# Unit transposes at a stage border, a reordered last product with its tiles copied and stored singly, and a moved table load

**Profile.** One profiled execution on the slowest core, in us unless ns is written; L12 is line 12 of the kernel. 1 busy time (PEld: TensorE's weight loads), 2 busy tenths in 40 slices (PEclk: granted clock), 3 DMA queues, 4 the chain that ended last, 5 costly groups with the idle time before them and its releaser, 6 DMA issues.

```text
span 1236.7 us, 25174 instructions
## 1 busy us (share of the span) xinstructions
PE 1190.2 (96%) x8085; PEld 1039.8 (84%) x8086; DVE 688.0 (56%) x1214; ACT 479.8 (39%) x965; POOL 478.3 (39%) x463
## 2 busy tenths in 40 slices
PE   4999999999999999999999999999999999999997
PEld 4777777787888999999999888888888888888886
DVE  7888988886525444544544445445445454454433
ACT  3666665565324433433333333332322323223211
POOL 8468777753573526174358462220020201100000
PEclk9999999999999999999999999999999999999999
DMA  6233343353477878687778864230030302101000
GB/s 227 72 110 121 125 134 104 104 172 117 173 225 225 233 223 247 200 257 233 237 234 266 240 222 152 58 103 27 26 77 26 103 26 54 49 26 52 26 1 26
DMA packets 109091, 164.78 MB, mean 133 GB/s; under 512 B 48336, under 2 KB 84944, under 8 KB 108496
## 3 DMA queue, kind: packets, MB, share of 16 engines
q1 hardware_dynamic: 97296, 115.68, 30.2%
q0 software_dynamic: 11712, 47.98, 12.4%
HBM read 107.45 MB, written 56.16 MB: 132 GB/s over the span
## 4 chain that ended last, share of the span: by engine, by line
PE 79%; POOL 5%; DMA 5%; issue 4%; DVE 3%; ACT 2%; SPq 1%; another core or an unknown queue 0%; DVEq 0%; ACTq 0%; POOLq 0%
PE pD L1991 14%; PE pD L2102 12%; PE pA L2102 12%; PE pA L2023 8%; PE pS L2023 8%; PE pA L2116 6%; PE pA L1800 5%; PE pX L2116 3%; PE pS L2116 3%; DMA hidP<-hid_rows 2%; DVE W L1285 1%; DMA hid_rows<-hid 1%; POOL qk L715 1%; DMA stage<-w 1%; POOL prods L731 1%
## 5 line engine op out<-in xcount | busy, mean ns | idle before, releaser
L1991 PE MATMUL pD<-we,xsH 128*128 x612 | 189.5, 391 | 0.1
L1800 PE MATMUL pA<-W 64*128 64x128 f32 (+3 forms) x1920 | 137.8, 284 | 17.1 <-DVE W L1285 11.6
L1733 DVE TENSOR_TENSOR gs<-pD,sig 128x512 f32<-128x512 f32 x72 | 49.8, 692 | 173.5 <-ACT sig L1216 145.1
L1800 PEld LDWEIGHTS pA<-W 64*128 64x128 f32 (+3 forms) x1920 | 113.5, 171 | 36.5 <-issue 17.7
L935 POOL DMA_INDIRECT pair<-y_sorted,y_row x40 | 39.2, 980 | 248.8 <-DMA z_rows<-pair 229.9
L1991 PEld LDWEIGHTS pD<-we,xsH 128*128 128x128 f32 x612 | 114.1, 188 | 22.3 <-issue 0.4
L1991 PE MATMUL pD<-we,xsL 128*128 x306 | 120.0, 392 | 0.0
L1216 ACT ACTIVATE sig<-pD 128x512 f32<-128x512 f32 x72 | 43.2, 600 | 196.6 <-PE pA L2102 193.0
L1285 DVE TENSOR_TENSOR W<-W,prods 128x512 f32<-128x512 f32 (+1 forms) x120 | 102.6, 861 | 21.3 <-PE pA L1800 16.9
L2023 PE MATMUL pA<-we,hidH 128*128 (+1 forms) x448 | 114.4, 336 | 0.0
L1465 DVE STREAM_TRANSPOSE pA<-hidP 128x512 f32<-128x512 f32 x98 | 64.6, 705 | 83.8 <-DMA hidP<-hid_rows 83.6
(11 more groups left out here) (288 smaller groups left out, 2731.1 us busy)
## 6 DMA issues: line engine op xcount, KB each, us to landing
hid_rows<-hid SPq DMA_DIRECT2D x49, 512.0 KB, 3.3
hidP<-hid_rows SPq DMA_DIRECT2D x196, 128.0 KB, 2.9
stage<-w POOLq DMA_DIRECT2D x48, 384.0 KB
qk<-qk_t SPq DMA_DIRECT2D x24, 512.0 KB, 3.7
y_sorted<-yo SPq DMA_DIRECT2D x53, 192.0 KB
xs<-x_sorted SPq DMA_DIRECT2D x200, 48.0 KB, 2.3
fT<-f_t SPq DMA_DIRECT2D x12, 512.0 KB, 5.0
vN<-v_n SPq DMA_DIRECT2D x24, 256.0 KB, 2.9
```

What stands on the lines that cost most here:

```text
L1733: dve.tensor_tensor(gs[:], pD[:, f % 2 * 512:f % 2 * 512 + TT], sig[f % 2][:], ALU.mult).then_inc(s_u, 1)
L1800: ins = pe.matmul(pA[par][keys, s, c * P:(c + 1) * P], both[r, 1, c, keys], both[r, 0, c], start=True, stop=True)
L1991: ins = pe.matmul(hidden_bank(t, h), (xsL if a else xsH)[t.par][:, k * P:(k + 1) * P], we[:, bass.ds(at + (b * WE + k * F + h * HF), HF)], ...
```

**Starting point.**

| what | before |
|---|---|
| median of 3 runs | 1229.58 us (1229.27 to 1231.06) |
| the profiled execution's own time | 1238.38 us |
| its span in the profile | 1236.7 us |
| mean granted TensorE clock | 0.997 |
| TensorE matmul busy | 1190.2 us, 96% of the span |
| VectorE busy | 688.0 us, 56% |
| ScalarE busy | 479.8 us, 39% |
| GpSimd busy | 478.3 us, 39% |
| TensorE's share of the chain that ended last | 79% |

**Task.**

```python
import numpy as np

def attn(q, k, v, f_logit):                      # (4, 8, 768, 48) each
    f = 1 / (1 + np.exp(-f_logit))
    state = np.zeros((B, H, D, D))
    for t in range(S):
        state = f[:, :, t, :, None] * state + np.einsum('bhd,bhe->bhde', k[:, :, t], v[:, :, t])
        y[:, :, t] = np.einsum('bhd,bhde->bhe', q[:, :, t], state)
    return y

def moe(x, w_gate, w_noise, noise, w1, w2):      # x (3072, 384), 8 experts, top 2
    noisy = x @ w_gate + np.log1p(np.exp(x @ w_noise)) * noise
    top2 = np.argpartition(-noisy, 2, axis=1)[:, :2]
    top2_w = softmax of the two chosen
    for e in range(E):
        for k in range(2):
            mask = top2[:, k] == e
            out[mask] += top2_w[mask, k, None] * (np.maximum(x[mask] @ w1[e], 0) @ w2[e])
    return out

def gated(x, w_gate, w_val, w_out, rms_g):       # (3072, 384) -> 1536 -> 384
    xn = x / np.sqrt(np.mean(x * x, axis=-1, keepdims=True) + 1e-06) * rms_g
    g = xn @ w_gate
    return (g / (1 + np.exp(-g)) * (xn @ w_val)) @ w_out

def reference(...):
    x = attn(...).transpose(0, 2, 1, 3).reshape(3072, 384)
    return gated(moe(x, ...), ...)
```

**Patch.** At the border TensorE makes 18 transposes of the identity into a part of bank `pD` that nobody reads, before the real transposes, and 6 more behind them. The wait for `s_last` stays ahead of them. ScalarE's load of the table for the root stands behind the high halves of the last slot instead of one slot earlier behind the copy of its rows. For the last block of the last wide tile the products are put in the order part, then bank, so the eight that need only `uH` come first. Each bank signals its own end; VectorE copies banks 0 and 2, ScalarE banks 1 and 3, and SyncE stores each quarter in a DMA of its own.

```diff
@@ -427,6 +427,9 @@
         s_ul = sem("s_ul")
         s_o = sem("s_o")
         s_fin = sem("s_fin")
+        s_end = sem("s_end")
+        s_fin_end = sem("s_fin_end")
+        s_out_end = sem("s_out_end")
 
         block = ctx.enter_context(nc.Block())
 
@@ -684,9 +687,16 @@
                 if (t + 1).before(NT2):
                     regroup(t + 1)
             wide_tiles(sp, wide)
-            store_tile(Tile(NT2 - 1, None, 2))
-            for s in s_out:
-                sp.wait_ge(s, 16 * (NT2 // 2))
+            t = NT2 - 1
+            for j in range(TS):
+                if j % 2:
+                    wait_alone(sp, s_fin_end, j // 2 + 1)
+                else:
+                    wait_alone(sp, s_fin, t * TS + j // 2 + 1)
+                sp.dma_start(out[t][:, j * DM:(j + 1) * DM], fin[t % 2][:, j]).then_inc(s_out_end, 16)
+            for n, s in enumerate(s_out):
+                sp.wait_ge(s, 16 * (NT2 // 2 - (n == t % 2)))
+            sp.wait_ge(s_out_end, 16 * TS)
 
         @block.gpsimd
         def _(pool):
@@ -1184,9 +1194,9 @@
                 if (t + 1).before(SLOTS):
                     for h in range(2):
                         high_h(t + 1, h)
+                if t.i is None and t.c == SLOTS - 2:
+                    act.preload_act_table_set("sqrt_and_others")
                 take_rows(t)
-                if t.i is None and t.c == SLOTS - 3:
-                    act.preload_act_table_set("sqrt_and_others")
             slots(act, slot)
 
 
@@ -1241,6 +1251,11 @@
                     sigmoid(t, f)
                     high_u(t, f)
             wide_tiles(act, wide)
+            t = Tile(NT2 - 1, None, 2)
+            for j in (1, 3):
+                act.wait_ge(s_end, j + 1)
+                act.wait_ge(s_out[t.par], t.over(2, 16))
+                act.copy(fin[t.par][:, j], out_bank(j)).then_inc(s_fin_end, 1)
 
         @block.vector
         def _(dve):
@@ -1770,7 +1785,11 @@
                     if f == 0 and t.c >= 1:
                         take_out(t - 1)
             wide_tiles(dve, wide)
-            take_out(Tile(NT2 - 1, None, 2))
+            t = Tile(NT2 - 1, None, 2)
+            for j in (0, 2):
+                dve.wait_ge(s_end, j + 1)
+                dve.wait_ge(s_out[t.par], t.over(2, 16))
+                dve.tensor_copy(fin[t.par][:, j], out_bank(j)).then_inc(s_fin, 1)
 
         @block.tensor
         def _(pe):
@@ -2104,11 +2123,26 @@
                                         start=n == 0, stop=n == len(order) - 1)
                 ins.then_inc(s_gv, 1)
 
+            def end_product(t, f, high, at):
+                for n, (a, b) in enumerate(PARTS):
+                    if a:
+                        pe.wait_ge(s_ul, t.times(F2C, f + 1))
+                    for j in range(TS):
+                        ins = pe.matmul(out_bank(j), (uL if a else uH)[f % 2][:, j * P:(j + 1) * P],
+                                        outL[:, f * DM:(f + 1) * DM] if b else high[:, at * DM:(at + 1) * DM],
+                                        start=False, stop=n == 2)
+                        if n == 2:
+                            ins.then_inc(s_end, 1)
+
             def last_product(t, f):
-                pe.wait_ge(s_ul, t.times(F2C, f + 1))
+                end = t.i is None and t.c == NT2 - 1 and f == F2C - 1
+                pe.wait_ge(s_uh if end else s_ul, t.times(F2C, f + 1))
                 if t.c == 0 and f % (F2C // THIRDS) == 0:
                     pe.wait_ge(s_last, 2 * THIRDS + f // (F2C // THIRDS) + 1)
                 high, at = (outHa, f) if f < OUT_A else (outHb, f - OUT_A)
+                if t.i is None and t.c == NT2 - 1 and f == F2C - 1:
+                    end_product(t, f, high, at)
+                    return
                 for j in range(TS):
                     if f == 0 and t.c >= 1:
                         pe.wait_ge(s_fin, t.times(TS, j - TS + 1))
@@ -2118,7 +2152,13 @@
                                         start=f + n == 0, stop=f == F2C - 1 and n == 2)
                 ins.then_inc(s_o, 1)
 
+            def run_on(n):
+
+                for _ in range(n):
+                    pe.transpose(pD[:, HF:HF + P], ident[:], ident[:])
+
             pe.wait_ge(s_last, 2 * THIRDS)
+            run_on(18)
             for k in range(KC):
                 for j in (0, 2, 1, 3):
                     if k == 0 and j < TS // 2:
@@ -2127,6 +2167,7 @@
                         pe.wait_ge(s_rms, TS + j)
                     ins = pe.transpose(first_bank(k)[:, j * P:(j + 1) * P], chunk(z_first[:, j], k), ident[:])
                 ins.then_inc(s_tz, 1)
+            run_on(6)
 
             def wide(t):
                 for f in range(F2C):
```

**Predicted.** TensorE was taken to bound the kernel at border and end, running without a gap between, so border savings arrive undiminished. Border 1.1 us plus end 2.2 us make 3.3 us: 1229.6 - 3.3 = 1226.3 us, range 1224.8 to 1228.4.

**Outcome.** Change in run time: -0.23%.

| what | before | after |
|---|---|---|
| median | 1229.71 us (1227.65 to 1235.39, 20 runs) | 1227.08 us (1224.31 to 1229.82, 20 runs) |
| ratio, 95% interval | | 0.9977 (0.9968 to 0.9986) |
| the profiled execution's own time | 1238.38 us | 1227.68 us |
| its span in the profile | 1236.7 us | 1226.0 us |

What follows compares the result with a forecast made beforehand.

Steps and rivals of the forecast that it cites:

- the 0.2% that the prediction gave a chance of 0.75: Whole kernel: faster by over 0.2% at chance 0.75, within 0.2% at 0.21, slower at 0.04.
- What the prediction feared most: Border and end: new instructions shift the code, engines wait for it, four stores land no sooner than one; 1232 us.
- 2.2 us forecast: End: earlier TensorE end, copies in pairs, last issue near 1231.6 instead of 1233.03, landing 0.8 us sooner; 2.2 us saved.
- one step had the wrong sign: End: eight products run before uH's low half is needed, so TensorE ends at 1230.2 instead of 1231.0.
- two sizes were off: End: last store issue starts near 1231.6 instead of 1233.03, and its bytes land about 0.8 us sooner after issue.
- this term of the sum: End: the last store carries a quarter of the bytes and lands about 0.8 us sooner after issue.
- 1.1 us forecast: Border: if the clock holds, an earlier last zH and faster gateH and gateL products together save 1.1 us.
- two terms: Border: last zH about 0.35 us earlier; last gateH product and three gateL products save 0.75 us.
- this term was too large: Border: transposes behind the fourth end sooner at full clock, so the last zH comes about 0.35 us earlier.
- The predicted 0.3 us delay: Border: 18 unit transposes last until about 773.8, delaying the first real ones 0.3 us; the fourth waits for ScalarE anyway.
- nothing forecast: Border: moving the table load brings high halves and sums up to 1 us forward, but the root stays behind the copy at 772.02.

Runs made afterwards that it cites:

- the border's parts alone: The 24 unit transposes and the moved table load put into the kernel before, its last product, copies and store kept; 1230.33 us against 1230.23 us, ratio 0.9994.

**Why the time fell by 2.6 us, and which steps of the prediction held.**

The kernel fell from 1229.71 to 1227.08 us, and 1226.3 us was predicted. The gain is 0.23%, with an interval of 0.14 to 0.32%: faster beyond the noise, but not beyond doubt over the 0.2% that the prediction gave a chance of 0.75. The main cause is the end of the kernel: from ScalarE's last cast of u's high half (uH) to the end of the span the trace has 9.44 us before and 7.02 us after, 2.42 us less. The second is the border of the last two stages, 0.84 us less in the two traces (17.10 to 16.26 us). Between them not a hundredth changed (448.18 us in both), so what is saved at the border arrives at the end, as predicted. The timed runs bear the first part out: the changed kernel without its unit transposes, which has the change at the end but not the clock's gain, ran at a ratio of 0.9982 (0.9973 to 0.9991) to the kernel before. What the prediction feared most, engines waiting at the new instructions, did not show: in no trace with them does TensorE pause at the border or at the end for a cause called "issue".

**The end: 2.2 us forecast, 2.42 us measured, but one step had the wrong sign and two sizes were off.** The prediction saw TensorE end 0.8 us sooner, because the eight products that need only the high half run first, and built the copies and the issues on that. This step failed. TensorE did start its last matmul 0.70 us sooner (2.71 us after uH's cast against 3.41). That did not bring the end forward. With the old bank order put back, and the four stores kept, the stretch took 6.78 us instead of 7.02.

In the old order the banks become ready one after another, and each of the four issues on SyncE starts just behind its own copy, the last 4.35 us after uH's cast. In the new order the banks become ready nearly together and the first of them 0.28 us later. All copies are done after 3.59 us, but the four issues then follow each other about 0.46 us apart, and the last starts after 4.52 us. So the issues are the chain in the new order only, and what TensorE had gained is lost in front of them. With one store for all the new order helps: 8.14 us without it, 7.35 with it.

What does bring the end forward are the copies and the stores. The copies of the change took the stretch from 9.44 to 8.14 us with the old order and one store (1.30 us). Four stores instead of one then took it to 6.78 us (1.36 us). The new order gave 0.24 us of that back. The change as it stands is the sum, 2.42 us.

The copies changed in two ways: each waits for its own bank instead of the last one, and they are spread over two engines. No run separates these. An estimate from the rows: in the old order the banks' copies start 2.28, 2.80, 3.32 and 3.85 us after uH's cast, 0.52 us apart, and the kernel before started its copies on VectorE alone 0.47 us apart. VectorE alone would so have kept up with the banks, and nearly all of the 1.30 us would be the wait for the own bank.

That the forecast of 2.2 us came close to 2.42 is in part luck. The last issue was to start 1.43 us sooner and started 1.25 us sooner (4.52 us after uH's cast against 5.77), and the bytes were to land 0.8 us sooner after it, which was too little.

**The store's size.** The prediction let a quarter of the bytes land 0.8 us sooner after the issue. The span ended 3.67 us after the start of the one store before, and 2.5 us after the start of the fourth one in the changed kernel, 1.2 us sooner; this term of the sum was too small. The Trainium skill, DMA: Bandwidth & Descriptors, "Anatomy of one DMA", gives about 2.0 us fixed and bytes at 436 GB/s for DMAs issued from GpSimd. An estimate by that page of the Trainium skill: 3.8 us for 786 KB and 2.45 us for 197 KB, 1.35 us apart. These stores are issued from SyncE, and the traces' 1.2 us is close to it.

**The border: 1.1 us forecast, 0.84 us measured.** That the unit transposes hold the clock is shown. With them the granted clock stays at 1.00 (2.4 GHz) throughout; in the same kernel without all 24 it falls to 0.50 (1.2 GHz) from the first real transposes on, after TensorE had been idle for 2.36 us, and from the root to valH, the first product of the value weights' high half, it takes 6.43 us instead of 5.78. All six traced kernels with them kept the clock at 1.00 there, and both without them lost it. What the six behind the real ones add to the 18 in front no run shows. The forecast had two terms. The products behind the last high half of the normed rows (zH) were to save 0.75 us and saved 0.72 between the two traces. The last zH itself was to come 0.35 us sooner and came 0.18 us sooner after the root: this term was too large. The three zH operations on ScalarE, about 0.6 us each, follow each other without a gap in the changed kernel, so they and no longer the transposes were the limit there. The predicted 0.3 us delay of the real transposes did not occur, since the root came later after TensorE's last product (1.46 us against 0.75) and the 18 unit transposes were over 0.17 us before the rows were ready.

What the clock costs here depends on when it falls and returns: 0.90 us from the root on between before and after, 0.65 us between the changed kernel with and without unit transposes. The Trainium skill, TensorE: Matmul & The Clock Gate, "HAM oscillation", tells how waits between groups of products return the array to the lower clock. Here the clock fell behind waits of 1.53 us (before) and 2.36 us (changed, without unit transposes). The Trainium skill, TensorE: Matmul & The Clock Gate, "Part 4: PE-mode transpose", holds that transposes do not bring up the full clock in the same way. By that the unit transposes could be expected to do nothing. Here 18 of them kept the clock at 1.00, so the measurement decides, for these float32 transposes and a clock that is already at full; whether they could raise a fallen one no run here shows.

**The table load: nothing forecast, nothing measured, but for another reason.** The prediction held the root behind the copy of TensorE's last output. That was nearly so in the trace before, where the sums were done only 0.2 us ahead of the copy. In the changed kernel the copy is done at 764.42, and the root starts at 765.02, behind the sum of the fourth group of rows; VectorE had waited 1.38 us for their gather, which landed at 763.29. With the table load alone put back, ScalarE's last high halves start 1.30 us later in the slot, and the root stays where it was: 10.46 us after the last transposes of `hid` against 10.48. In the traces of all eight kernels this distance lies between 10.42 and 10.68 us.

**What stays open.** The timed runs of the border's parts alone gave a ratio of 0.9994 (0.9982 to 1.0007), too wide for a gain of 0.65 us; that part rests on the traces. The kernels with the old order, with one store and with both were executed once each, so the 0.24 us and the other parts of the end are read from stretches and not from medians. Such stretches repeat within about 0.1 us from trace to trace (7.02, 7.06 and 7.07 us in three kernels with the same end). The border's 0.84 us is less sure: from the last transposes of `hid` to the root, ahead of the unit transposes' effect, the eight traces differ by 0.26 us. That the gathers, issued one by one by GpSimd, are what the root waits for is read from the trace; no run moved them.

**What to carry to other kernels.**

At the end of a kernel, look first at what is done one after another behind the last matmul: copies that wait for the last bank and one large store cost more here than the order of the products. If stores are split, let the pieces become ready one after another, so that each issue can go out behind its own piece. When all pieces are ready together the issues themselves become the chain, so two changes that each help alone need not add up. Where a busy TensorE has to wait for a microsecond or two, transposes into a place that nobody reads can keep its clock for the work behind the wait, as they did here; and a change of a few microseconds is best read by stretches between fixed instructions, when whole spans differ by more than it.

**What the runs showed that was not expected.**

The trace of the kernel before has a pause in TensorE's last output, called "issue", with the next product at 769.81. None of the traces of the seven other kernels has it, and it did not move the root, which lay 10.42 us after the transposes there as well. The start of these transposes itself lay at 761.98 us in that trace and between 751.50 and 754.61 in the seven others, though no edit touches what runs ahead of them. Most of this stands far from the border. Against the changed kernel, ScalarE's same instructions were 1.3 us late at 274 us and 7.4 us late at 346 us of the trace before. In between, from 327 to 331 us, the trace before has a mean granted clock of 0.58 and the changed kernel's 1.00. What started it no run shows. The stage behind the border repeated within 0.01 us.

A gathered group took 3.40 to 3.61 us from GpSimd's last issue to the end of VectorE's wait, more than a store of 197 KB took to the end of the span (2.5 us).
